# Stores of the inverse 64-point step: from GpSimd's queue to ScalarE's own, in a Fourier mixer with two expert layers

## The edit

The two stores of a unit are issued by ScalarE on its own DMA queue, behind the copy, after a wait for that copy to complete. GpSimd's loop keeps the weight loads, and its wait for the unit's copy stands now at the head of the unit, ahead of the load, where it stood behind it.

```diff
@@ GpSimd
-            dv = vd.rearrange("(s r) c d -> r c s d", r=2)
             for u in range(UN):
-                b, q = divmod(u, QN)
+                pool.wait_ge(s_vb, u + 1)
                 if u in W2_LOAD:
                     pool.wait_ge(s_wt, min(W2_LOAD[u], len(W2_UNIT)))
                     load_w2f(pool, W2_LOAD[u])
...
                 if u in W2_EARLY:
                     load_w2f(pool, W2_EARLY[u])
-                pool.wait_ge(s_vb, u + 1)
-                for r in range(2):
-                    pool.dma_start(dv[r, b * R2:(b + 1) * R2, 2 * q:2 * q + 2, :],
-                                   vb[r * R2:(r + 1) * R2, u % 2, :].rearrange("p (s d) -> p s d", d=D)
-                                   ).then_inc(s_vst[u % 2], 16)
@@ ScalarE
+            dv = vd.rearrange("(s r) c d -> r c s d", r=2)
+
             def second_copy(u):
                 act.wait_ge(s_i, u + 1)
                 if u >= 2:
                     act.wait_ge(s_vst[u % 2], 32 * (u // 2))
                 act.activation(vb[:, u % 2, :], ps[:, 2, :], ACT.Copy).then_inc(s_vb, 1)
+                b, q = divmod(u, QN)
+                act.wait_ge(s_vb, u + 1)
+                for r in range(2):
+                    act.dma_start(dv[r, b * R2:(b + 1) * R2, 2 * q:2 * q + 2, :],
+                                  vb[r * R2:(r + 1) * R2, u % 2, :].rearrange("p (s d) -> p s d", d=D)
+                                  ).then_inc(s_vst[u % 2], 16)
```

## What the kernel has to compute

```python
# x: (4, 2496, 256)
X = np.fft.rfft(x, axis=1)
Yr = Xr @ w_r - Xi @ w_i + b_r
Yi = Xr @ w_i + Xi @ w_r + b_i
Yr, Yi = soft_threshold(Yr, 0.01), soft_threshold(Yi, 0.01)
y = np.fft.irfft(Yr + 1j * Yi, n=2496, axis=1)
# layer 1 (9984 tokens, 8 experts): softmax gate, argmax expert
out[mask] = gate_w[mask, None] * (np.maximum(x[mask] @ w1[e], 0.0) @ w2[e])
# layer 2: each expert takes its 1248 best tokens, in order of the logits
out[mask] = np.maximum(x[mask] @ w1[e], 0.0) @ w2[e]
```

## Baseline

| | |
|---|---|
| median of 3 runs | 1765.9 us (1757.83 to 1768.63) |
| the profiled execution | 1763.64 us, span 1761.8 us |
| TensorE busy, whole span | 93% |
| VectorE, ScalarE, GpSimd busy | 63%, 39%, 27% |
| mean granted TensorE clock | 0.941 |
| TensorE's wait for stage 3's reads, 260 to 378 us | 1.8 us, once |
| VectorE's waits for `load_w2f` before the transposes | 18.2 us, two times |

### Its profile

One profiled execution on the slowest core, in us unless ns is written; L12 is line 12 of the kernel. 1 busy time (PEld: TensorE's weight loads), 2 busy tenths in 40 slices (PEclk: granted clock), 3 DMA queues, 4 the chain that ended last, 5 costly groups with the idle time before them and its releaser, 6 DMA issues.

```text
span 1761.8 us, 35931 instructions
## 1 busy us (share of the span) xinstructions
PE 1631.5 (93%) x12862; PEld 1480.5 (84%) x12862; DVE 1111.0 (63%) x2316; ACT 680.6 (39%) x1329; POOL 481.2 (27%) x466
## 2 busy tenths in 40 slices
PE   4969998899999999999999986799999898989998
PEld 2857886666599999999999986688979797979998
DVE  1544453534576676676676667877786868695741
ACT  1213332222166666666666620323131313132341
POOL 1111212210144434434434400204132322223152
PEclk8989999986699999999999998899999999999999
DMA  7767656655143443443443411111112121202210
GB/s 217 185 199 229 218 171 154 157 183 205 32 135 121 142 133 120 143 133 120 144 132 120 140 40 49 30 55 54 61 48 67 42 73 36 78 30 85 71 60 30
DMA packets 119065, 195.57 MB, mean 111 GB/s; under 512 B 17405, under 2 KB 95742, under 8 KB 115174
## 3 DMA queue, kind: packets, MB, share of 16 engines
q1 hardware_dynamic: 97526, 142.39, 25.3%
q0 software_dynamic: 21440, 51.80, 11.1%
HBM read 139.95 MB, written 54.19 MB: 110 GB/s over the span
## 4 chain that ended last, share of the span: by engine, by line
PE 72%; DVE 16%; DMA 4%; SPq 4%; issue 2%; POOL 1%; ACT 0%; POOLq 0%; DVEq 0%
PE ps L1256 15%; PE ps L1237 15%; PE ps L1333 11%; PE ps L1319 7%; PE ps L1090 5%; PE ps L1296 3%; DVE region_b L636 3%; PE ps L1115 2%; PE ps L1275 2%; DVE hidden_low L1902 2%; PE ps L1058 2%; PE ps L1211 2%; PE ps L1136 2%; PE ps L1075 1%; PE ps L1129 1%
## 5 line engine op out<-in xcount | busy, mean ns | idle before, releaser
L1012 POOL DMA_INDIRECT region_a<-rows_mixed,rows_of_tile_now x92 | 136.7, 1486 | 392.4 <-DVE rows_of_tile_now L1827 243.2
L1027 POOL DMA_INDIRECT region_b<-rows_after_moe,rows_of_expert x80 | 97.2, 1215 | 505.4 <-DVE rows_of_expert L738 483.5
L1256 PE MATMUL ps<-tile_w_high,tile_hidden_high 128*128 128x264 f32 x736 | 212.7, 289 | 0.0
L1237 PE MATMUL ps<-tile_x_high,tile_w_high 128*128 128x256 f32 x736 | 208.2, 283 | 2.1 <-issue 1.7
L1256 PE MATMUL ps<-tile_w_low,tile_hidden_high 128*128 128x264 f32 x736 | 208.9, 284 | 0.0
L1256 PE MATMUL ps<-tile_w_high,tile_hidden_low 128*128 128x264 f32 x736 | 208.6, 283 | 0.0
L1237 PE MATMUL ps<-tile_x_high,tile_w_low 128*128 128x256 f32 x736 | 208.1, 283 | 0.0
L1237 PE MATMUL ps<-tile_x_low,tile_w_high 128*128 128x256 f32 x736 | 208.1, 283 | 0.0
L1333 PE MATMUL ps<-expert_w_high,hidden_high 128*128 128x256 f32 (+1 forms) x640 | 192.5, 301 | 0.0
L1844 DVE TENSOR_TENSOR tile_w_low<-region_a,tile_w_high 128x1024 fp32r<-128x1024 f32 x92 | 113.9, 1238 | 118.4 <-ACT tile_w_high L1480 118.3
L1333 PE MATMUL ps<-expert_w_low,hidden_high 128*128 128x256 f32 (+1 forms) x640 | 186.4, 291 | 0.0
(11 more groups left out here) (245 smaller groups left out, 4035.1 us busy)
## 6 DMA issues: line engine op xcount, KB each, us to landing
region_a<-in_moe_w SPq DMA_DIRECT2D x46, 1024.0 KB, 5.2
region_c<-in_moe_w SPq DMA_DIRECT2D x16, 1024.0 KB, 7.1
rows_after_moe<-region_a SPq DMA_DIRECT2D x46, 260.0 KB, 2.4
region_b<-stage_out SPq DMA_DIRECT2D x80, 128.0 KB, 3.1
stage_out<-region_a POOLq DMA_DIRECT2D x80, 128.0 KB, 3.7
region_b<-in_moe_w SPq DMA_DIRECT2D x8, 1024.0 KB, 10.4
stage_out<-region_b SPq DMA_DIRECT2D x24, 320.0 KB
region_a<-stage_out SPq DMA_DIRECT2D x24, 320.0 KB
```

What stands on the lines that cost most here:

```text
L1012: pool.indirect_dma_start(xs[:, s, :], None, rows1, bass.IndirectOffsetOnAxis(ap=idx_now[:, s:s + 1], axis=0), bounds_check=TP * GC, oob_i ...
L1027: pool.indirect_dma_start(xg[0:m, q, :], None, rows2, bass.IndirectOffsetOnAxis(ap=list_i[0:m, q:q + 1], axis=0), bounds_check=NT * P - 1, ...
L1237: last = pe.matmul(ps[:, 1 + f // 2, f % 2 * TR:(f % 2 + 1) * TR], w[:, k, f * P:(f + 1) * P], x[:, k, :], start=(n == 0), stop=(n == len( ...
L1256: last = pe.matmul(ps[:, 5 + s, 0:DG], h[:, f, s * P:(s + 1) * P], w[:, f, :], start=(f + n == 0), stop=(f == KF - 1 and n == 2))
```

## On the chip

New time over old: 1.0116, so slower.

The changed kernel takes 1785.87 us (median of four runs, 1780.38 to 1792.27) against 1767.27 us: ratio 1.0116, 95% interval 1.0064 to 1.0167. It is slower by some 19 us. The profiled execution has 1780.38 us and a span of 1778.5 us, 16.7 us more than before.

What follows compares the result with a forecast made beforehand. TensorE was taken to set the pace up to 361 us. Late loads 9 us plus ScalarE's issues 6 minus 1.8 for earlier stores made about 13 us on 1765.9: 1779 us, slower by 0.7%, range 1766 to 1791.

Steps and rivals of the forecast that it cites:

- The likeliest case: Whole kernel: time within 1% of before, chance 0.69; slower by over 1% had 0.28, faster by over 1% 0.03.
- the three loads: GpSimd's weight loads before three transposes, the first behind unit 31: each starts one unit late, 9 us lost in sum.
- the stores: Stores moved to ScalarE land sooner: gain at most the 1.8 us TensorE waited once for stage 3's reads.
- ScalarE's issues: Two issues and a wait, 1.4 us behind every copy; TensorE stands 0.8 us in eight two-step units: 6 us.
- The first load: Load before unit 31's transpose: starts at 282.7 instead of 279.2 us, 3.5 us lost.
- The second load: Starts at 311.3 us, transpose at 321.4 while TensorE is ready at 318.9: 2.5 us lost.
- The third load: Last piece out at 337.1 instead of 331.8 us; other traffic partly over, so 3 of 5.3 us counted lost.

## Looking back

### Why the prediction was right on the direction and low on the size

The prediction was slower by 13 us, 1779 us, with a range of 1766 to 1791 us; the kernel took 1785.87 us against 1767.27, slower by 19 us. The direction and the main mechanism, weight loads that go out one unit late and for which TensorE then stands, were right. The likeliest case, a loss within 1%, wasn't: the ratio is 1.0116. That the total came within 6 us is in part luck: the three loads cost 15.1 us where 9 were forecast, the stores gave nothing where 1.8 were, and a wait for other reads near 100 us happened to be 3.3 us shorter.

**The main cause.** The wait for a unit's copy now stands ahead of the weight loads on GpSimd. With the loads put back ahead of the wait and the stores left on ScalarE, the kernel took 1738.19 us: the place of that wait costs 48 us. With the loads made late and the stores left on GpSimd, it took 1781.75 us against 1766.15, so the late loads are enough by themselves, without ScalarE's issues. They cost 16 us there and 48 us with the stores on ScalarE: only in the second case do they also take back what the moved stores bring, 17.8 us in the tail of stage 3 and 9.3 us ahead of it. Loads 1, 2 and 3 are transposed behind units 31, 34 and 37, load 7 later, behind the last unit. In the changed kernel load 1 alone put back gave 21 us (1764.75 us; 14.0 us between the profiled executions), load 7 alone 15 us (1770.49 us), and load 7 alone made late, in the kernel with stores on ScalarE and the other loads early, cost 18 us (1738.19 to 1755.98).

**The first load: 3.5 us forecast, 11.8 us measured.** The prediction moved the start by one unit and left the time to landing as it was. But the late start also swaps its place with 1.9 MB of reads for stage 3 on SyncE's queue. Before, the load started at 279.24 us and the reads at 281.28; after, the reads at 282.39 and the load at 284.61. Its last piece then took 17.44 us to land instead of 10.07. When the reads were held until the load had landed, the same late load took 5.53 us and the kernel 1771.6 us, 14 us less. With the loads ahead of the wait and the stores on ScalarE, the load had a lead of 4.0 us on the reads and took 5.39 us. TensorE's wait grew from 7.0 to 18.2 us; the other 0.6 us is the product behind it, 6.14 us for 5.57.

**The second load: 2.5 us forecast, 4.2 us measured.** The wait itself was near the forecast. The prediction left out that the product behind such a wait runs at the lower clock: its 16 matmuls took 5.33 us, and 3.57 us in the kernel before, where nothing had to be waited for. That is 1.8 us of the 4.2.

**The third load: 3 us forecast, 0.9 us won.** It started 23.2 us later (352.56 against 329.38 us), of which 17.5 us are the delay that the whole kernel had by then, and its last piece landed in 7.46 us instead of 13.95. The prediction had named this, that part of the other traffic would be over, but gave it too little: the loss turned into a small gain.

**ScalarE's issues: 6 us forecast, 5.2 us measured.** One issue took 625 ns, near the 607 ns of SyncE from which the forecast was made. TensorE stood for the delayed copy at most 0.8 us at a time, as forecast, 4.2 us in all between 50 and 460 us, and once 1.0 us for a copy of stage 1. The changed kernel was all the same only 1.5 us behind at 274 us, as TensorE's wait for SyncE's reads of another stage near 100 us took 11.7 us in place of 15.0. It took 11.7 to 14.7 us in the seven kernels with the stores on ScalarE and 15.0 and 15.6 us in the two with them on GpSimd; whether the stores do that, no run shows.

**The stores: "worth at most 1.8 us" was the step that failed.** Moved alone, with the loads where they were, they made the kernel 28 us faster (1738.19 us). On GpSimd's queue the last stores stood behind load 7: it was issued at 359.70 us, they at 362.01, 1.0 us after their copy was done, and the last landed 7.3 us after its issue. The place in the queue isn't what makes the landing long: with the loads late and the stores ahead of them on GpSimd, the last store took 7.4 us as well, where on ScalarE's queue it took 4.3 us, beside the same load. Why it takes longer on GpSimd's queue isn't shown. TensorE then stood only 1.6 us for the reads that follow them. The prediction counted those 1.6 us and not what comes behind: TensorE's granted clock went from 1.00 to 0.50 (2.4 to 1.2 GHz) at 379.3 us and stayed there until 427.1 us. With the stores on ScalarE and load 7 ahead of the last copy, there was no such wait, the clock was at 0.50 in the tail for 3 us only (396.8 to 400.2 us), and the tail took 69.4 us in place of 87.2. Another 9.3 us had been gained before it, mostly since the first load landed in 5.39 us in place of 10.07. The change can't show this gain, since it also puts load 7 beside the last stores and reads: TensorE stands 1.9 us for them again and the tail takes 88.4 us.

**What stays open.** With sixteen more matmuls in the 1.9 us pause of the changed kernel the clock held for 13 us longer and then fell at the next pause; the kernel took 1779.67 us, 6 us less. So the pause is one place where the clock goes, not the only one. With load 7 alone late, TensorE waited 2.4 us for the reads and the clock held for 12.9 us more. What the fall costs hangs on what follows. In all nine profiled executions the clock of the tail came back during the next product of a weight load (16 matmuls of 128x256): in the kernel before at 427.1 us, the product running from 422.96 to 428.59, with the stores on ScalarE and all loads early at 400.2 us, the product running from 396.22 to 401.48. It never came back in the steps of stage 3 ahead of it. No run moved a product, so that it is the product that brings the clock back isn't shown. Why the clock holds in some executions of one and the same kernel (with load 7 alone late, two of ten at 1738 us where the rest took 1753 to 1761) wasn't settled, nor was load 2's and load 3's share taken apart by a run.

Two statements of the Trainium skill bear on this. Its page "DMA: Bandwidth & Descriptors", section "Issuing engines are not separate DMA queues", says that transfers started by ScalarE, SyncE and GpSimd run on the same 16 DMA engines and interleave. The trace agrees: GpSimd's load took 17.44 us beside SyncE's reads and 5.53 us without them. Its page "TensorE: Matmul & The Clock Gate", section "What's actually happening", knows two states of the engine, 1.2 and 2.4 GHz, and says that recent activity sets them. The windows agree on the two levels: 1.00 up to the pause, 0.50 behind it. That activity sets them can't be read from the profile's busy time alone: between 380 and 385 us TensorE is busy for 5.00 of 5.00 us at 0.50.

### What to carry to other kernels

When a wait moves in the program of an engine that issues transfers, list every transfer behind it, and for each of them what other queues send in the same microseconds: the first load cost 11.8 us, where its late start alone had been priced at 3.5 us, as 1.9 MB of reads were now ahead of it. When stores leave a queue, look at when the last of them goes out and how long it takes to land on either queue (7.3 us against 4.3 us here). And price a pause of TensorE with the clock behind it, up to the place where the trace shows it come back: at half clock for 48 us here in one kernel, for 3 us in another.

### What the runs showed of the hardware that was not expected

A pause of 1.6 us ahead of a stretch of small matmuls (128x8 and 117x117, between steps of 120x512) was followed by 48 us at half clock, though the profile has TensorE busy in nearly all of it (5.00 of 5.00 us in most windows); against the kernel without that wait the tail was 17.8 us longer. In the profiled executions of the kernel before, the changed one and four more, TensorE stood 1.6 to 5.0 us for the reads, and the clock fell between 1 us ahead of their landing and 2 us behind it and was at 0.50 for 48 to 51 us. In that of the kernel with load 7 alone late it fell 12.9 us behind the landing and was at 0.50 for 31 us. With the stores on ScalarE and all loads early there was no such wait, and it was at 0.50 for 3 us. And which of them happens can differ between executions of one kernel: ten runs of the changed kernel with its first load one unit sooner went from 1740.19 to 1767.96 us, with mean granted clocks from 0.958 to 0.941.
